# Attention followed by a capacity-routed mixture of experts: the first routing choice taken inside attention, one-hot rows laid along columns in round 0, the first weight load in halves, and extra matmuls in the gaps of TensorE

## The diff under test

1. **First choice within attention.** The steps from `best` to `onehot` and the first comparison `over` are one function, `choose_first`, over a range of token columns. DVE runs it for columns 0 to 4 of each batch (tiles 0 to 19) in six pieces inside tiles NT - 2 and NT - 1, and makes `cand16` right after `digit_i`. In the second block only the last column of each batch (4 of 24) is left, and the first `tally` takes the 20 other columns first.
2. **End of the first search.** The chosen expert's number is kept as `chosen` (made beside the last tally), so that `mine` is one comparison, and `GQ` is written straight; `GQf` and `pick` follow. Digit 0 has one step less in a row. `mark` (the table `left` for round 1) comes after `idx`.
3. **One-hot rows along columns**, round 0 only: `hot0` is [lane, tile] with tiles next to each other, compared with `iota_h` and `lane16`, all fp16 in SBUF; PE reads its weights from it with a step of 24 elements. POOL makes `iota_h` in tile 20.
4. **w1 in halves.** Each expert's `w1` is loaded by two DMAs with a semaphore each. POOL makes two rests of `w1` ahead of the gathers, ACT two of the four roundings of `w2` after the transposed rows.
5. **Fillings.** `busy` issues matmuls of 384 columns whose result nobody reads: 17 in the last tile, 4 after the search, 7 and 15 about the `place` steps, 2 after each gather's transposes.
6. `KR`, the ring of k tiles, is 11 instead of 12.

```diff
@@ -39,6 +39,12 @@
+def busy(nc, PS, bank, w, times):
+    for _ in range(times):
+        nc.tensor.matmul(PS[:, bank, 0:DM], w[:, 0, 0:C], w[:, 0, :], start=True, stop=True, skip_group_check=True)
@@ -50,7 +56,7 @@
         NB = NT // 4
...
+        KR = 11
@@ -558,6 +564,12 @@
+            def choose(n, i):
+                if n == NT - 2 and i == 0:
+                    dve.wait_ge(lg_sb, 2 * (NT - B))
+                if n == (NT - 2 if i < 3 else NT - 1):
+                    stepped(choose_first(nc.vector, rc, logits, 0, COLS - 1, i))
@@ -603,7 +615,10 @@
                 beta_rest(n, 0)
+                choose(n, 0)
                 residual(n, 1)
+                choose(n, 1)
+                choose(n, 3)
@@ -613,7 +628,10 @@
                 beta_rest(n, 1)
+                choose(n, 2)
+                choose(n, 4)
                 residual(n, 2)
+                choose(n, 5)
@@ -625,10 +643,14 @@
                 if n == NT - 2:
...
+                    dve.wait_ge(digit_ok, DIGITS)
+                    half = CANDS // 2
+                    stepped(nc.vector.tensor_scalar(rc["cand16"][:, 0:half], rc["digit_i"][:, 0, 0:half], -1, None, ALU.bitwise_xor))
+                    stepped(nc.vector.tensor_copy(rc["cand16"][:, half:CANDS], rc["digit_i"][:, 0, 0:half]))
@@ -799,6 +821,9 @@
                 prod24(n)
+                if not nxt:
+                    pe.wait_ge(wo_rounded, WP)
+                    busy(nc, PS, 0, w_out_hi, 4)
@@ -807,11 +832,15 @@
                     level2(n + 1)
+                else:
+                    busy(nc, PS, 0, w_out_hi, 3)
...
                     gate(n - 1)
+                if not nxt:
+                    busy(nc, PS, 0, w_out_hi, 2)
@@ -884,7 +917,45 @@
         "pair_w": sb("pair_w", [C, PAIRS + 1, 3, E]),
+        "iota_h": sb("iota_h", [C, C, HOT], F16),
...
+COLS = S // C
+def choose_first(v, rc, logits, lo, hi, i):
...
+        return t.rearrange("p (a c) e -> p a c e", c=COLS)[:, :, lo:hi, :]
+    n, w = B, hi - lo
+    best, top = cols(rc["best"][:, :]), cols(rc["top"][:, :])
+    tmp, lg, pref, onehot = rows(rc["tmp"][:, :, :]), rows(logits[:, :, :]), rows(rc["pref"][:, :, :]), rows(rc["onehot"][:, :, :])
+    each = lambda t: t.unsqueeze(3).to_broadcast([C, n, w, E])
+    if i == 0:
+        return v.tensor_reduce(best, lg, AX.X, ALU.max)
+    if i == 1:
+        return v.tensor_tensor(tmp, lg, each(best), ALU.is_equal)
+    if i == 2:
+        return v.tensor_tensor(tmp, tmp, pref, ALU.mult)
+    if i == 3:
+        return v.tensor_reduce(top, tmp, AX.X, ALU.max)
+    if i == 4:
+        return v.tensor_tensor(onehot, tmp, each(top), ALU.is_equal)
@@ -917,6 +991,7 @@
...
+    nc.gpsimd.tensor_copy(k["iota_h"][:, :, :], k["iota_i"][:, :].unsqueeze(2).to_broadcast([C, C, HOT])).then_inc(shaped, 1)
@@ -974,6 +1048,7 @@
...
+        hot0 = hot[:, :, :].rearrange("p m c -> p (m c)").rearrange("p (c m) -> p c m", m=NT)
@@ -1046,7 +1121,9 @@
                     sp.wait_ge(filled, FILLED["A", k - 1, KF - 1])
-                sp.dma_start(w1_sb[:, :, :], w1[bass.ds(e, 1), :, :].rearrange("a (k p) f -> p (a k) f", p=C)).then_inc(w1_ld, 16)
+                wide = w1[bass.ds(e, 1), :, :].rearrange("a (k p) f -> p (a k) f", p=C)
+                sp.dma_start(w1_sb[:, :, 0:F // 2], wide[:, :, 0:F // 2]).then_inc(w1_ld, 16)
+                sp.dma_start(w1_sb[:, :, F // 2:F], wide[:, :, F // 2:F]).then_inc(w1_ld2, 16)
@@ -1080,10 +1157,11 @@
+            for q in range(2):
+                split_w1(0, q)
...
                 gather(0, j)
-            for q in range(3):
-                split_w1(0, q)
+            split_w1(0, 2)
@@ -1134,8 +1212,8 @@
...
-                    act.wait_ge(w1_ld, 16 * (k + 1))
+                if q in (0, KF // 2):
+                    act.wait_ge(w1_ld2 if q else w1_ld, 16 * (k + 1))
@@ -1173,10 +1251,12 @@
                 round_w1(0, q)
-            for q in range(PARTS):
+            for q in range(2):
...
                 take(("T", 0, d), None)
+            for q in range(2, PARTS):
+                round_w2(0, q)
@@ -1229,20 +1309,23 @@
-                chain(v.tensor_scalar(cand16[:, 0:CANDS // 2], digit_i[:, 0, 0:CANDS // 2], -1, None, ALU.bitwise_xor))
-                chain(v.tensor_copy(cand16[:, CANDS // 2:CANDS], digit_i[:, 0, 0:CANDS // 2]))
...
                     nc_ = CANDS - c0
-                    for lo, hi in zip(OVER, OVER[1:]):
+                    if i == 0:
+                        choose_first(v, rc, logits, COLS - 1, COLS, 5).then_inc(over_ok, 1)
+                    for lo, hi in zip(OVER, OVER[1:]) if i else ():
...
+                    if last:
+                        chain(v.tensor_tensor(top[:, :], top[:, :], home[:, :], ALU.add))
+                        chain(v.tensor_scalar(chosen[:, :], top[:, :], float(E), float(-E), ALU.is_gt, ALU.mult))
+                        chain(v.tensor_tensor(chosen[:, :], chosen[:, :], top[:, :], ALU.add))
@@ -1257,24 +1340,26 @@
...
-                        chain(v.tensor_scalar(cand16[:, :], digit_i[:, 1, :], cur[:, 0:1], None, ALU.bitwise_xor))
+                        v.tensor_scalar(negs[:, :], neg[:, :], 1, None, ALU.logical_shift_right).then_inc(dv, 1)
...
+                        chain(v.tensor_scalar(base16[:, :], digit_i[:, 1, :], delta[:, 0:1], None, ALU.bitwise_xor))
+                        chain(v.tensor_scalar(cand16[:, :], base16[:, :], negs[:, 0:1], None, ALU.bitwise_xor))
...
                 if r == 0:
-                    chain(v.tensor_tensor(onehot[:, :, :], t, ebc(top[:, :]), ALU.is_equal))
+                    for i in range(5):
+                        chain(choose_first(v, rc, logits, COLS - 1, COLS, i))
...
                 else:
@@ -1287,17 +1372,22 @@
...
-                chain(v.tensor_scalar(pick[:, :], full, pickrank[:, 0:1], None, ALU.is_equal))
...
-                chain(v.tensor_tensor(t, onehot[:, :, :] if r == 0 else T, pbc, ALU.mult))
-                chain(v.tensor_reduce(mine[:, :], t, AX.X, ALU.add))
                 if r == 0:
-                    chain(v.scalar_tensor_tensor(GQf[:, 0, :], best[:, :], thr, mine[:, :], ALU.is_gt, ALU.mult))
-                    chain(v.scalar_tensor_tensor(GQf[:, 1, :], best[:, :], thr, mine[:, :], ALU.is_equal, ALU.mult))
+                    chain(v.tensor_scalar(mine[:, :], chosen[:, :], pickrank[:, 0:1], None, ALU.is_equal))
+                    v.scalar_tensor_tensor(GQ[:, 0, :], best[:, :], thr, mine[:, :], ALU.is_gt, ALU.mult).then_inc(dv, 1)
...
+                    v.scalar_tensor_tensor(GQ[:, 1, :], best[:, :], thr, mine[:, :], ALU.is_equal, ALU.mult).then_inc(gq_ok, 1)
+                    dve.wait_ge(gq_ok, 1)
+                    chain(v.tensor_copy(GQf, GQ[:, :, :]))
+                    chain(v.tensor_scalar(pick[:, :], full, pickrank[:, 0:1], None, ALU.is_equal))
                 else:
+                    chain(v.tensor_scalar(pick[:, :], full, pickrank[:, 0:1], None, ALU.is_equal))
...
-                v.tensor_copy(GQ[:, :, :], GQf).then_inc(gq_ok, 1)
+                    v.tensor_copy(GQ[:, :, :], GQf).then_inc(gq_ok, 1)
@@ -1313,16 +1403,25 @@
...
                 for h in range(NT // HOT):
...
+                    part = slice(HOT * h, HOT * h + HOT)
+                    if r == 0:
+                        v.tensor_tensor(hot0[:, :, part], iota_h[:, :, :], lane16[:, part].unsqueeze(1).to_broadcast([C, C, HOT]),
+                                        ALU.is_equal).then_inc(hot_ok, 1)
+                    else:
...
+                def mark():
...
                 chain(v.tensor_tensor(tmp[:, :, :], ebc(sel), pbc, ALU.max))
...
+                if r:
+                    mark()
@@ -1364,16 +1466,20 @@
                         m = HOT * h + j
-                        last = mm(PS[:, 4, 4 * NT:4 * NT + 2 * MT_TOK], hot[:, m, :], tok3[:, m, :, :].rearrange("p s a -> p (s a)"),
+                        last = mm(PS[:, 4, 4 * NT:4 * NT + 2 * MT_TOK], hot0[:, :, m] if r == 0 else hot[:, m, :], tok3[:, m, :, :].rearrange("p s a -> p (s a)"),
@@ -1517,14 +1623,18 @@
                 share(i)
+            busy(nc, PS, ACC, w_out_hi, 4)
...
                 place(0, i)
+                if i in (0, PLACES - 1):
+                    busy(nc, PS, ACC, w_out_hi, 15 if i else 7)
...
+                busy(nc, PS, ACC, w_out_hi, 2)
```

73 lines of the change are left out of this document (46 added, 27 removed).

## The program it belongs to

```python
# attention: q, k, v of shape (4, 8, 768, 48), beta (4, 8, 768)
k_n = k / (np.linalg.norm(k, axis=-1, keepdims=True) + 1e-06)
for t in range(S):
    kt, vt, bt = (k_n[:, :, t], v[:, :, t], beta[:, :, t, None])
    y[:, :, t] = np.einsum('bhd,bhde->bhe', q[:, :, t], state)
    v_old = np.einsum('bhde,bhd->bhe', state, kt)
    state = state + bt[:, :, :, None] * np.einsum('bhd,bhe->bhde', kt, vt - v_old)
# routing and experts: x is (3072, 384), w_gate (384, 8), w1 (8, 384, 1024), w2 (8, 1024, 384)
logits = x @ w_gate
for idx in np.argsort(-logits.flatten()):      # best pair first, every expert takes cap = 384
    tok, e = (int(idx) // E, int(idx) % E)
    if assigned[tok] >= 0 or counts[e] >= cap: continue
    assigned[tok] = e; counts[e] += 1
for e in range(E):
    out[assigned == e] = np.maximum(x[assigned == e] @ w1[e], 0.0) @ w2[e]
# dense layer: w_in (384, 2048), w_out (2048, 384)
h = out @ w_in
return (h * (1.0 / (1.0 + np.exp(-h)))) @ w_out
```

## The kernel as it stood

| | |
|---|---|
| median of 3 runs | 1035.21 us |
| lowest, highest | 1029.94, 1037.18 us |
| the profiled execution | 1034.64 us |
| its span, first to last instruction | 1032.9 us |
| busy: PE, DVE, ACT, POOL | 92%, 62%, 40%, 51% |
| mean granted clock of PE | 0.967 |

### Profiler output for the unedited kernel

How to read it: one execution, slowest core, us unless ns; L and a number is a source line. 1 busy time by engine, 2 the same in 40 slices (tenths; PEclk the granted TensorE clock), 3 DMA queues, 4 the chain that set the end, 5 groups by cost and what they waited for, 6 DMA issues and landing times.

```text
span 1032.9 us, 32441 instructions
## 1 busy us (share of the span) xinstructions
PE 946.8 (92%) x13967; PEld 884.6 (86%) x13967; DVE 644.3 (62%) x1556; ACT 417.5 (40%) x962; POOL 524.2 (51%) x651
## 2 busy tenths in 40 slices
PE   4888898888988539999999999999999999999997
PEld 3787788787877529999999999999999999999997
DVE  6777676767665388767677657657758758642000
ACT  3444454444433133344344335335335326326322
POOL 3234555555560026466457458449449438538533
PEclk9999999999998559999999999999999999999999
DMA  9322222211110040040030130030030030030000
GB/s 318 117 57 66 65 66 65 57 51 50 50 42 20 9 145 2 1 146 24 9 138 23 41 106 23 5 142 25 1 138 24 9 134 20 16 131 16 23 1 23
DMA packets 31567, 61.97 MB, mean 60 GB/s; under 512 B 3776, under 2 KB 23360, under 8 KB 31040
## 3 DMA queue, kind: packets, MB, share of 16 engines
q1 hardware_dynamic: 28352, 50.45, 15.2%
q0 software_dynamic: 3072, 9.44, 2.9%
HBM read 50.44 MB, written 9.44 MB: 58 GB/s over the span
## 4 chain that ended last, share of the span: by engine, by line
PE 61%; DVE 2%; POOL 1%; issue 0%; DMA 0%; ACT 0%; POOLq 0%; DVEq 0%
PE PS L1397 59%; PE PS L1376 1%; PE PS L1415 1%; PE PS L1367 0%; POOL act_t L1062 0%; POOL xgT L1062 0%; PE PS L1352 0%; DVE hot L1318 0%; POOL w_lo L1066 0%; DMA xg<-x_rows,idx 0%; DVE over L1240 0%; POOL xg L1073 0%; PE PS L1382 0%; DVE hits L1247 0%; POOLq L929 0%
## 5 line engine op out<-in xcount | busy, mean ns | idle before, releaser
L1062 POOL TENSOR_TENSOR act_t<-whole,act_t 128x384 fp32r<-128x384 f32 x192 | 199.7, 1042 | 251.5 <-ACT whole L1134 250.6
L1128 ACT ACTIVATE act_t<-PS 128x384 fp32r<-128x384 f32 x192 | 94.6, 493 | 351.9 <-PE PS L1397 351.3
L1397 PE MATMUL PS<-w_out_hi,act_t 128*128 128x384 f32 x768 | 222.7, 345 | 0.5 <-POOL act_t L1062 0.5
L1397 PE MATMUL PS<-x2T,w_in_hi 128*128 128x384 f32 x768 | 219.5, 343 | 0.0
L1397 PEld LDWEIGHTS PS<-x2T,w_in_hi 128*128 128x128 f32 x768 | 141.6, 189 | 0.7 <-ACT x2T L1126 0.4
L1397 PEld LDWEIGHTS PS<-w_out_hi,act_t 128*128 128x128 f32 x768 | 139.5, 188 | 1.0 <-POOL act_t L1062 0.8
L1397 PE MATMUL PS<-w_out_lo,act_t 128*128 128x384 f32 x384 | 131.5, 342 | 0.0
L1397 PE MATMUL PS<-x2T,w_in_lo 128*128 128x384 f32 x384 | 130.9, 341 | 0.0
L1397 PE MATMUL PS<-xgT,w_hi 128*128 128x384 f32 x384 | 109.4, 344 | 1.1 <-ACT whole L1132 0.6
L1397 PE MATMUL PS<-act_t,w_hi 128*128 128x384 f32 x384 | 105.7, 335 | 0.0
L1134 ACT ACTIVATE whole<-PS 128x384 f32<-128x384 f32 x192 | 93.6, 487 | 0.0
(11 more groups left out here) (220 smaller groups left out, 1818.6 us busy)
## 6 DMA issues: line engine op xcount, KB each, us to landing
w_sb<-moe_w SPq DMA_DIRECT2D x16, 1536.0 KB, 8.2
k_in<-k_t SPq DMA_DIRECT2D x24, 192.0 KB, 3.3
KQ<-q_t SPq DMA_DIRECT2D x48, 96.0 KB, 2.2
v_in<-v_t SPq DMA_DIRECT2D x24, 192.0 KB, 2.7
x_rows<-ysb SPq DMA_DIRECT2D x48, 96.0 KB, 2.2
w_in<-moe_w_in SPq DMA_DIRECT2D x1, 3072.0 KB, 12.1
w_out<-moe_w_out SPq DMA_DIRECT2D x1, 3072.0 KB, 19.4
xg<-x_rows,idx POOLq DMA_INDIRECT x24, 3.1
```

The costliest lines, as they stand in the source:

```text
L1062: nc.gpsimd.tensor_tensor(lo, whole_of(t), hi.bitcast(F32), ALU.subtract).then_inc(rest_ok, 1)
L1128: nc.scalar.activation(hi, src, func).then_inc(hi_ok, 1)
L1397: ins = mm(o, a, b, start=start, stop=stop, skip_group_check=True)
```

## Measured

The kernel now needs 0.55% less time.

| | before | after |
|---|---|---|
| median, lowest, highest of 20 runs | 1033.87, 1029.94, 1041.68 us | 1029.49, 1020.81, 1036.22 us |
| ratio after to before, 95% interval | | 0.9945, 0.9925 to 0.9965 |
| profiled execution, its span | 1034.64, 1032.9 us | 1020.81, 1019.1 us |

The change saves 0.55%, 5.7 us of 1034 (3.6 to 7.8 by the interval; the two medians lie 4.4 apart). The profiled executions differ by 13.8 us, and that is not the change: in tile 22, ahead of nearly everything that was edited, the new one is already 7.2 us early (the last `rb` step at 318.04 instead of 325.27). So I compare stretches, not ends.

The account below looks back on a forecast made before the run. Successive chains bound it: PE in the last tile at clock 0.50, DVE to the indices, then gather, transposes and rounding. +0.5 - 4.1 - 4.1 - 0.6 = -8.3 from 1034.64 gives 1026.3 us; low end 1022.5, high end 1032.2 and a little.

Parts of the forecast that it names:

- POOL's gathers waited for the rests: Sign of being wrong: in the second block, POOL's gathers are held up by its rests of w1.
- gather to first pass: Second block, gather, transposes, ACT's rounding: no gain of its own; 0.4 more at clock 1.00, 1.1 less at 0.50.
- Last tile: Attention's last tile: fillings keep PE's clock at 1.00 instead of 0.50, shortening its instructions; -4.1 us if it holds.
- clock doesn't hold: Rival, attention's last tile: clock falls despite fillings, which overrun, +1.8 for -4.1, giving 1032.2 us; chance 0.2.
- Tile NT - 2: Second-last attention tile: the digit_ok wait and two cand16 steps delay the state sum, +0.5 us; choose pieces cost nothing.
- Block and search: Second block: fewer, narrower steps and a shorter tally at its start, -2.0 us; shorter end of the first search, -1.0.
- One-hot rows: Second block, four DVE instructions before the indices: gain between 0 and 1.6 us, middle taken, -0.8.
- the rival: One-hot instructions run twice as fast, all operands being 16-bit: 0.8 us more gain, 1025.5 us; chance 0.2.
- It just fits.: Second block: POOL finishes two rests of w1 at 375.2, just before the first gather could start at 375.3.
- The half load is late: Rival: w1's first half lands late, delaying ACT, POOL's rests and gathers; slower than before, 1036 us; chance 0.03.
- Gathers against weights: Rival, second block: gathers queue behind w2's load, about +1.3 us, giving 1027.6; chance 0.1.
- First passes: PE's first 15 passes in the second block: clock 1.00, but nine end with POOL's three rests; others gain -0.6 us.

Follow-up runs that it names:

- 5: Changed kernel with the first round's one-hot rows in the form of before (32-bit lanes, place along the rows); ratio to the kernel before 0.9946.
- experiment 6: Changed kernel with the wait for the digits and the two cand16 steps moved from tile NT - 2 to the last tile; ratio to the kernel before 0.9953.
- 7: Kernel before plus one part of the change alone, PE's 17 fillings in attention's last tile; ratio to the kernel before 0.9969.
- 1: Changed kernel with all three rests of w1 behind the gathers in round 0; ratio to the kernel before 0.9944.
- experiment 3: Changed kernel without the 32 fillings of the second block, those in the last tile kept; ratio to the kernel before 0.9973.
- second profile: The changed kernel itself run and profiled once more, nothing edited; ratio to the kernel before 0.9934.
- 4: Changed kernel with DVE's rests of w2 in round 1 one count later (SPLIT_FROM[1] 2 instead of 1); ratio to the kernel before 0.9946.

## Looking back

### Why the prediction was right, and where its terms were off

The forecast was -8.3 us against the profiled execution of before, 1026.3; measured are -5.7 by the timing and -6.6 by stretches, and the median, 1029.49, lies in the range. Of the prediction's own three signs of being wrong one came: POOL's gathers waited for the rests. The range was wide enough to hold that. (Its low end, 1022.5, is 0.3 under what its own terms give.) The stretches against the terms:

| step | predicted | measured |
|---|---|---|
| tile NT - 2 and last tile | +0.5 - 4.1 = -3.6 | -3.95 (a) |
| start of the block, end of the search | -2.0 - 1.0 = -3.0 | -3.04 (b) |
| one-hot rows, indices | -0.8 - 0.3 = -1.1 | +0.08 (c) |
| gather to first pass | 0 | +0.13 (d, e) |
| first passes | -0.6 | -0.10 (f) |
| later passes | 0 | +0.28 |

- *Last tile.* The mechanism held. In all twelve profiles of kernels with these fillings the clock was 1.00 from the tile's second-last `rb` step to its end (in 5 it was still 0.50 shortly before); in both without them it fell there. The instructions shrank as read from the earlier trace rows: `gate` to 0.83, `apply` to some 1.1. The chain from `rb` to the logits lost 4.6 us, 1.0 more than the two terms together; 0.6 of it was given back where the store of `ysb`, which the prediction did not name, became the last wait. That -3.95 lies so near -3.6 is in part luck: misses of both signs met. The rival "clock doesn't hold" did not occur.
- *Tile NT - 2.* The state sum did come 0.5 later, as priced, but the +0.5 did not reach the path: without these steps in this place PE pauses 0.45 us at the next `outputs` instead (experiment 6), and without any of them (7) the stretch is no shorter.
- *Block and search.* -2.0 was 1.92: `hits` at 339.44, 1.69 after the first step. Each step had been priced by a row of its kind. (b) is 19.60 to 19.63 in all twelve profiles with these edits and 22.67 and 22.68 in the two without; no run takes its parts apart.
- *One-hot rows.* 0.52 each, between the start of the first and the end of the fourth: the lower bound of the range, not the middle, and the rival had the instruction right. The rule cited from the Trainium skill, "VectorE: DVE Perf Modes", section "What auto-detection actually checks", agrees: 3.54 to 2.06 us with all operands of 16 bits and along columns. But its 1.5 us did not reach the path.
- *"It just fits."* This is the step that failed. The rests of `w1` were to be done at 375.2, 26.3 after the block's start, and ended 27.2 after it, since the first half of `w1` was ready for ACT 24.65 us after the start, not 23.9. The term that was mis-sized is the half load: it was to land 2.1 us before a whole one would, half of the 4.2 us that `w2` took behind `w1`. It landed 4.9 us after its issue, where the whole took 6.3 in the kernel before and 6.6 in experiment 7: 1.4 to 1.7 us sooner. The gather then waits for them in POOL's order in any case, and DVE's last two steps wait beside them. That takes what rows, indices and ordering had gained (1 and 5). "The half load is late" was a rival, at 0.03, with a larger size in mind.
- *Gathers against weights*, at 0.1, is what happened too: +1.2 to the data (4.56 against 3.34). (e) made up 1.1 of it here, because the later transposes no longer wait for their gathers: all three had landed. It was not the clock, to which the prediction gave 0.4, as experiment 3 has 2.86 at 0.50 without fillings. In the second profile, where the clock fell among the transposes and their fillings, (e) made up only 0.4.
- *First passes.* The clock was 1.00 from the first pass and gave next to nothing, because POOL's rests of `xgT` set the pace: DVE's rest of `w2` beside them cost POOL 0.7 us (4), and without that (f) is 6.86, 0.8 under the kernel before. In the second profile 1.00 came 0.9 us after the first pass, and (f) is the same, 7.57. The -0.6 did not follow from its own figures either: nine passes by 3.5 us and six at 0.167 end at 4.5, 0.3 under the 4.80 of before.

### What to carry to other kernels

An engine's busy share says little about the clock's worth; read the same instructions at both clocks, put cheap work in the chain's gaps, and look at what ends last then: here it was the store. Before moving work ahead of a critical issue on an in-order queue, ask when its own input lands, and what it does to small steps on the engine beside it. A load issued early "because the queue is free" can cost the small transfer behind it more than the load gains: order the transfers by who waits for them.
